# Level-4 scores copied by ScalarE, and the order of masks, weight splits and loads changed, in a fused recurrent attention and two MLPs

## The edit

1. Levels 4 and 5 (LV - 2 and LV - 1) are copied by ACT from both banks in one instruction. For level 4 these are four copies (two blocks, two groups of 16 keys), for level 5 two. This holds for all steps but step 0's first half, and DVE's masks of level 4 go. The counts of the semaphores masked and low_copied change with it, and the waits on them.
2. For the levels below 4 DVE does the mask before next_w.
3. split_hi(i + 3) stands inside both_signs(i), between pos and round_g, where it had stood after round_g. The tiles and their order are the same.
4. The loads of step 1's first half go out one after each of the weight tiles 8 to 13, in the order KU, RU, K, W, R, V.
5. In unit 0, make_ru for step 1's first half moves from tile 6 to tile 8.

```diff
--- before.py
+++ after.py
@@ -63,7 +63,7 @@
         return visits_at(N, 2 * f) + visits_at(N, 2 * f + 1)
 
 
-    U_AT = {N: (9, 6, 12) if N == 0 else (11, 11, 13) for N in range(NC - 1)}
+    U_AT = {N: (9, 8, 12) if N == 0 else (11, 11, 13) for N in range(NC - 1)}
 
 
     PLACES = (0, 1, 2, 3, 4, 5, 6, 7, 0, 1, 4, 5, 6, 7, 0, 1)
@@ -85,11 +85,14 @@
     def masked_at(c, l, g):
-        return 10 * g + 2 * (l + 1) if c == 0 else 20 * c + (2 * (g + 1) if l == 0 else 4 + 4 * l)
-
-    def low_at(c, g):
-        return 4 * (g + 1) if c == 0 else 8 * (c + 1)
+        return 10 * g + 2 * (l + 1) if c == 0 else 2 + 16 * c + (2 * (g + 1) if l == 0 else 4 + 4 * l)
+
+    def low_at(c, l, g):
+        if c:
+            return 12 * c + (6 if l == LV - 2 else 10)
+        return (8 if l == LV - 2 else 10) if g else 4
 
     def added_at(c, g, b):
         return 4 * c + 2 * g + b + 1 if c < NC - 1 else 4 * c + g + 1
@@ -230,10 +233,10 @@
         def emptied(engine, c, x):
             kind, l, gs = x
             g = gs[-1]
-            if kind == "L" and l < LV - 1:
+            if kind == "L" and (l < LV - 2 or l < LV - 1 and is_first(c, gs)):
                 engine.wait_ge(masked, masked_at(c, l, g))
             elif kind == "L":
-                engine.wait_ge(low_copied, low_at(c, g))
+                engine.wait_ge(low_copied, low_at(c, l, g))
             elif kind == "kk":
                 engine.wait_ge(kk_ready, 4 * c + 2 * (g + 1))
             elif kind == "kv":
@@ -320,14 +323,9 @@
                 for f in (5, 6, 7):
                     next_tile(f)
                 load_v(0, 1)
-                for f in range(8, 14):
+                for f, load_it in zip(range(8, 14), (load_ku, load_ru, load_k, load_w, load_r, load_v)):
                     next_tile(f)
-                load_k(1, 0)
-                load_ku(1, 0)
-                load_w(1, 0)
-                load_ru(1, 0)
-                load_v(1, 0)
-                load_r(1, 0)
+                    load_it(1, 0)
                 for f in range(14, NT):
                     next_tile(f)
                 load_k(1, 1)
@@ -439,16 +437,22 @@
                         act.wait_ge(r_kept, l)
                     nc.scalar.copy(halves(r_of[(l + 1) % 2], l)[0], halves(r_of[l % 2], l)[0]).then_inc(r_kept, 1)
 
+
                 def copy_low(c, x):
-                    gs = x[2]
+                    _, l, gs = x
                     p, n = pairs(gs)
-                    act.wait_ge(scored, scored_at(c, LV - 1, gs[-1]))
-                    act.wait_ge(masked, masked_at(c, LV - 2, gs[-1]))
-                    for a in range(2):
-                        for b in range(2):
-                            src = psum[pair_banks(c, x)[a]][TB * b:TB * b + 32, 0:n * 32]
-                            dst = A[TB * b:TB * b + 32, p:p + n, a, 32:64]
-                            nc.scalar.copy(dst, src.rearrange("p (q j) -> p q j", q=n)).then_inc(low_copied, len(gs))
+                    h = 1 << l
+                    act.wait_ge(scored, scored_at(c, l, gs[-1]))
+                    act.wait_ge(masked, masked_at(c, LV - 3, gs[-1]))
+                    at = pair_banks(c, x)[0]
+                    for b in range(2):
+                        for m in range(TB // 2 // h):
+                            key = TB * b + 2 * h * m
+                            src = banks[key:key + h, at * 512:(at + 2) * 512].rearrange("p (a c) -> p a c", a=2)[:, :, 0:n * 32]
+                            dst = A[key:key + h, p:p + n, :, (2 * m + 1) * h:(2 * m + 2) * h]
+                            nc.scalar.copy(dst.rearrange("p q a j -> p a q j"),
+                                           src.rearrange("p a (q j) -> p a q j", q=n)[:, :, :, m * h:(m + 1) * h]
+                                           ).then_inc(low_copied, len(gs))
 
                 def copy_kk(c, x):
                     g = x[2][0]
@@ -483,7 +487,7 @@
                         nc.scalar.copy(new[:, :, b], of_b).then_inc(s_added, 1)
 
                 def after(c, x):
-                    if x[0] == "L" and x[1] == LV - 1:
+                    if x[0] == "L" and x[1] >= LV - 2:
                         copy_low(c, x)
                     elif x[0] == "kk":
                         copy_kk(c, x)
@@ -508,6 +512,8 @@
                     h = psum[i % HR][:, 0:n]
                     nc.scalar.activation(neg[:, i % PR, 0:n], h, ACT.Relu, scale=-1.0)
                     nc.scalar.activation(pos[:, i % PR, 0:n], h, ACT.Relu).then_inc(relu_ready, 1)
+                    if 2 <= i and i + 3 < NT:
+                        split_hi(i + 3)
                     if i < ROUNDED:
                         round_g(i)
 
@@ -557,8 +563,6 @@
                     for f in range(NT):
                         if f < NT - 1:
                             activate(NT * N + f + 2)
-                        if N == 0 and f + 5 < NT:
-                            split_hi(f + 5)
                         for s in (2 * f, 2 * f + 1):
                             for c, x in visits_at(N, s):
                                 after(c, x)
@@ -717,9 +721,14 @@
                 def after(c, x):
                     kind, l, gs = x
                     if kind == "L":
+                        of_next = gs if l or c == 0 else BOTH
                         if l or gs[-1]:
-                            next_level(c, l, gs if l or c == 0 else BOTH)
-                        mask(c, x)
+                            next_k(c, l, of_next)
+                            next_r(c, l, of_next)
+                        if l < LV - 2:
+                            mask(c, x)
+                        if l or gs[-1]:
+                            next_w(c, l, of_next)
                     elif kind == "kv" and c == 0:
                         second_state(x)
                     elif kind == "kv":
@@ -796,7 +805,7 @@
                 next_level(0, LV - 2, (0,))
                 mask(0, FIRST[LV - 3])
                 low_first(FIRST[LV - 1])
-                dve.wait_ge(low_copied, low_at(0, 0))
+                dve.wait_ge(low_copied, low_at(0, LV - 1, 0))
                 mask(0, FIRST[LV - 2])
                 next_k(0, LV - 1, (0,))
                 split_lo(0)
@@ -904,8 +913,8 @@
                     g = x[2][0]
                     if c == 0:
                         pe.wait_ge(loaded_v[g], 16)
-                    pe.wait_ge(masked, masked_at(c, LV - 2, g))
-                    pe.wait_ge(low_copied, low_at(c, g))
+                    pe.wait_ge(masked, masked_at(c, LV - 2 if is_first(c, x[2]) else LV - 3, g))
+                    pe.wait_ge(low_copied, low_at(c, LV - 1, g))
                     at = pair_banks(c, x)
```

## The computation

```python
for t in range(S):
    kt, vt, rt, wt = (k[:, :, t], v[:, :, t], r[:, :, t], w[:, :, t])
    cur = np.einsum('bhd,bhe->bhde', u[None] * kt, vt)
    y[:, :, t] = np.einsum('bhd,bhde->bhe', rt, state + cur)
    state = wt[:, :, :, None] * state + np.einsum('bhd,bhe->bhde', kt, vt)
...
h = x @ w_in;  g = np.maximum(h, 0.0) + alpha * np.minimum(h, 0.0);  x = g @ w_out      # 384 -> 2048 -> 384
h = x @ w_in;  g = h * np.clip(h + 3.0, 0.0, 6.0) / 6.0;             return g @ w_out
```

## The kernel as it stood

| | |
|---|---|
| Median of 3 runs | 981.41 us (978.12 to 982.6) |
| The profiled execution's own time | 982.53 us |
| Span of its profile | 980.6 us |
| PE busy | 950.9 us (97%) |
| PEld busy | 795.1 us (81%) |
| DVE busy | 604.7 us (62%) |
| ACT busy | 293.5 us (30%) |
| POOL busy | 51.3 us (5%) |
| Mean granted clock of TensorE | 0.983 of 2.4 GHz |

### One profiled run, no edit

The page is one execution under the profiler, slowest core; times in us unless marked ns, Lnnn a source line. Parts: engine busy times, 40 slices in busy tenths (PEclk is TensorE's granted clock), DMA queues, the critical chain, the costliest instruction groups (busy, mean ns, idle before and its releaser), DMA issues.

```text
span 980.6 us, 23742 instructions
## 1 busy us (share of the span) xinstructions
PE 950.9 (97%) x10708; PEld 795.1 (81%) x10708; DVE 604.7 (62%) x917; ACT 293.5 (30%) x575; POOL 51.3 (5%) x38
## 2 busy tenths in 40 slices
PE   6889989999999999999999999999999999999998
PEld 4879887888888788878888888888888888888886
DVE  6767866873985578568646995544545355445443
ACT  5555135134323423351333322221222122212211
POOL 0000000000000000000003771000000000000000
PEclk7979899999999999999999999999999999999999
DMA  6773035015003300520004331010010010000000
GB/s 192 210 178 93 3 115 142 3 58 165 34 2 122 103 33 7 164 87 2 2 2 161 97 97 65 0 65 1 1 65 1 0 65 1 33 1 1 33 1 32
DMA packets 18740, 59.75 MB, mean 61 GB/s; under 512 B 2416, under 2 KB 2672, under 8 KB 18640
## 3 DMA queue, kind: packets, MB, share of 16 engines
q1 hardware_dynamic: 18640, 58.25, 19.6%
HBM read 48.80 MB, written 9.44 MB: 59 GB/s over the span
## 4 chain that ended last, share of the span: by engine, by line
PE 83%; DVE 9%; DMA 2%; issue 2%; ACT 2%; SPq 0%; DVEq 0%; ACTq 0%
PE banks L1002 36%; PE banks L987 35%; PE banks L871 6%; DMA A<-in_r_dram 2%; DVE pos L740 2%; DVE gh L744 2%; PE banks L920 1%; PE banks L897 1%; DVE gl L751 1%; PE banks L884 1%; PE banks L933 1%; DVE A L632 1%; DVE W L617 1%; PE banks L945 1%; DMA W<-in_w_dram 1%
## 5 line engine op out<-in xcount | busy, mean ns | idle before, releaser
L1002 PE MATMUL banks<-gh,wsp 128*128 128x512 f32 (+1 forms) x1248 | 400.6, 379 | 1.3 <-DVE y2T L782 1.3
L1002 PEld LDWEIGHTS banks<-gh,wsp 128*128 128x128 f32 x1248 | 232.6, 190 | 44.0 <-DVE gl L751 1.6
L1002 PE MATMUL banks<-gl,wsp 128*128 128x512 f32 (+1 forms) x624 | 234.1, 375 | 0.0
L756 DVE SCALAR_TENSOR_TENSOR pos<-pos,banks 128x512 f32<-128x512 f32 x96 | 66.0, 688 | 175.2 <-ACT pos L517 175.2
L987 PE MATMUL banks<-xh_even,wsp 128*128 128x512 f32 (+1 forms) x672 | 155.2, 367 | 0.6 <-ACT xh_even L475 0.3
L740 DVE SCALAR_TENSOR_TENSOR pos<-neg,minus_slopes,pos 128x512 f32<-128x512 f32 (+1 forms) x112 | 86.7, 774 | 109.0 <-ACT pos L510 108.9
L517 ACT ACTIVATE pos<-banks,three 128x512 f32<-128x512 f32 x96 | 66.3, 691 | 283.9 <-PE banks L987 283.9
L987 PE MATMUL banks<-xh_odd,wsp 128*128 128x512 f32 x576 | 148.2, 393 | 0.0
L1002 PEld LDWEIGHTS banks<-gl,wsp 128*128 128x128 f32 x624 | 118.8, 190 | 19.7
L987 PEld LDWEIGHTS banks<-xh_even,wsp 128*128 128x128 f32 x672 | 115.5, 192 | 20.8 <-ACT xh_even L475 0.9
L987 PEld LDWEIGHTS banks<-xh_odd,wsp 128*128 128x128 f32 x576 | 106.9, 188 | 22.3
(11 more groups left out here) (70 smaller groups left out, 640.7 us busy)
## 6 DMA issues: line engine op xcount, KB each, us to landing
stage<-in_w_dram SPq DMA_DIRECT2D x32, 384.0 KB, 3.3
K<-in_k_dram SPq DMA_DIRECT2D x12, 448.0 KB, 3.9
R<-in_r_dram SPq DMA_DIRECT2D x12, 448.0 KB, 6.9
W<-in_w_dram SPq DMA_DIRECT2D x12, 448.0 KB, 4.2
KU<-in_k_dram SPq DMA_DIRECT2D x11, 448.0 KB, 3.7
A<-in_r_dram SPq DMA_DIRECT2D x11, 448.0 KB, 6.0
V<-in_v_dram SPq DMA_DIRECT2D x12, 384.0 KB, 7.2
xin<-x_dram SPq DMA_DIRECT2D x6, 768.0 KB, 5.9
```

The lines of the kernel that those rows point to most:

```text
L756: nc.vector.scalar_tensor_tensor(out=pos[:, j], in0=pos[:, j], scalar=6.0, in1=psum[i % HR], op0=ALU.min, op1=ALU.mult).then_inc(g_ready, 1)
L1002: last = nc.tensor.matmul(psum[YBANK + window][:, 0:n], w_[a][:, window * 128:(window + 1) * 128], g_[b], start=(f == 0 and j == 0), stop= ...
```

## Timing with the edit

New time over old: 0.9905, so faster.

The changed kernel takes 971.38 us (median of 4 runs, 969.67 to 973.15), the kernel before 982.0 (4 runs beside them): a ratio of 0.9905, with a 95% interval of [0.9881, 0.9929] that lies wholly below 1. The forecast of 970.5 was 0.9 us low. The profiled execution took 972.92 us, 9.6 less than that of before, where 12.0 were worked out.

The account below looks back on a forecast made before the run. The prediction took PE as the bound nearly throughout, with gaps and lost clock to win only in units 0 and 1 (ceiling 22.6 us). 6.8 + 5.2 = 12.0 us off 982.53 gave 970.5 us, range 966 to 976.5.

Parts of the forecast that it names:

- Loads, make_ru: Unit 0: RU issued near 34 us, ACT's 3.13 us wait goes, tile 9 held at no cost, make_ru's 1.30 us off the path.
- Unit 0: 6.8 us worked out: 36 to 97 us: 4.6 us gained by kk's start, 2.2 more from kk, a result and kv at full clock.
- the split order: Unit 0: weight split ahead of rounding fills ACT's wait, making DVE 0.6 us earlier at level 2.
- What follows is PE's own work.: Unit 0 behind kk, a result and kv: only PE's own work follows, so the 6.8 us stay.
- Unit 1: 5.2 worked out: 97 to 168 us: earlier masks, ACT's copies and no half clock bring kk from 131.70 to 126.5, 5.2 us.
- as long as before: The stretch after unit 1: its length would not change.
- Level-4 copies: ACT, four of 16x512: 2.39 us together, upper bound 4.8; covered in steps 2 to 5, else 0.7 us late each.
- The clock's rival: Units 0 and 1: the clock still falls after new gaps of 1.2, 1.0 and 0.75 us; 973.5 to 976.5, chance 0.25.
- The slower rival: Level 5, five steps: ACT's level-4 copies become the bound, at 1.9 us per copy; 987 or more, chance 0.03.
- the others: DVE's queue takes the gain, 977 to 979 (0.08); RU no earlier, 978 to 981 (0.06); better, 965.5 to 967 (0.05).

Follow-up runs that it names:

- experiment 7: The changed kernel with only RU's load early, after weight tile 9; KU, K, W, R and V follow tile 13: 969.2 us, ratio 0.9887.
- e12: The kernel of experiment 7 (only RU's load early) with the weight splits after rounding again: ratio 0.9925, profiled 971.96 us.
- e1: The kernel before with the new load order and make_ru at tile 8, nothing else: ratio 0.9952, profiled 977.65 us.
- e5: The kernel before with the new load order alone, make_ru staying at tile 6: ratio 0.9959, profiled 978.55 us.
- e7: The changed kernel with w ahead of the masks again: ratio 0.9931, profiled 973.9 us.
- e3: The changed kernel with level 4 masked by DVE and level 5 in four copies, as before: ratio 0.9929, profiled 973.38 us.
- e8: The changed kernel with the weight splits after rounding again: ratio 0.9909, profiled 971.48 us.
- e4: The changed kernel with each of ACT's level-4 copies made twice, the first into memory nothing reads: ratio 0.9940, profiled 976.07 us.

## Looking back

### Why the prediction was right, point by point

- **Loads, make_ru.** Right in every part: held queue (KU's issue at 32.67 us), RU's issue, no wait of ACT, tile 9 not late. What had no term was the load on the DMA engines, and this is the step that cost most of what was missing. I had costed the six transfers at nothing because none of them was waited for; their cover was reckoned for their data alone, not for what else goes over the same engines.
- **Unit 0: 6.8 us worked out, 5.3 gained.** Level 2 came at 49.60 for 47.55, level 3 at 54.1 for 52.0, level 4 at 58.59 for 57.6, level 5 at 61.36 for 60.85, kk at 64.46 for 63.45. The 2.05 us at level 2 are the gap and the half clock behind it: the level-1 mask had ended at 47.3, as reckoned, when PE was still with the tile before. DVE's queue gave back half of it by kk: 1.0 us lost. Without the gap (experiment 7) A gained 7.4 us, more than my 6.8, as the split order is then worth about 2 us by e12 (A's 2.45 less the gap of 0.54) and not the 0.6 that I had given it at level 2.
- **"What follows is PE's own work."** Wrong by 0.5 us: y waits 0.56 us for DVE's state (second_state), which empties its bank. With PE 5 us earlier, DVE's 1.01 us for it came to light.
- **Unit 1: 5.2 worked out, 5.18 gained.** The starts were right to 0.1 us, except level 4, which came 0.3 earlier. Some 3.0 us of it are the half clock, which e1 and e5 were spared in B without any edit in unit 1; the other 2.2 are shorter gaps, and e7 and e3 give their parts: 1.0 us for w behind the masks (2.05 with the half clock that came there), 1.5 for level 4 on ACT.
- **Behind unit 1: "as long as before".** Wrong by 1.2 us in this profile. The A transfer of step 2's first half was issued at 134.40 (before: 145.10) and took 7.9 us instead of 6.7; make_ru waited 1.60 us for it and the y copies stood behind it on ACT. It varies: e8 has the same loads and no such wait (C 39.32).
- **Level-4 copies.** The nearest row was the price (578 ns), partitions gave nothing; with twice the work they are about 0.2 us late in each of steps 2 to 5.
- **Sum.** 12.0 - 1.0 - 0.5 - 1.2 = 9.3, against 9.6 in the profile. That the median came within 0.9 us of the forecast is in part luck: the profiled execution missed it by 2.4 us, and whether the clock falls behind a gap moves a stage by 1 to 3 us.
- **Rivals.** The clock's rival was half right: a short stretch in unit 0, but after a gap that it didn't name, and none in unit 1. The slower rival asked for 1.9 us per copy; doubling the copies cost 1.1 us in unit 0, 1.8 in unit 1 and 0.9 behind them. None of the others shows.

### What to carry to other kernels



### What the runs showed of the hardware

- PE can stop in the middle of a run of ready matmuls, for 1.1 to 2.3 us, when the DMA share is above 1.0; in e5, at 0.93 over 40 to 44 us, it was 0.17 us, in e12, at 0.82 over 38 to 42, 0.54. In each of these PE went on 1.3 to 1.6 us after a 16 KB packet of the instruction queue q8 had landed.
- The length of a gap alone doesn't decide on the clock. It fell to half (1.2 GHz) after 1.42 us (before), 1.43 (e7) and 1.77 (after), and stayed at full speed after 1.39 (e3), 1.43 (e1), 1.84 (e3), 1.95 (e8) and even 2.08 (e4). The Trainium skill (TensorE: Matmul & The Clock Gate, "Why this matters for your kernels") asks to avoid gaps of more than about 3 us; the three drops here came after less than 2.
- ACT's copies of the scores went by the columns: 578 ns for 16 x 512, as for 32 x 512 before, 1007 ns for 32 x 1024, and 0.54 us from one to the next where several follow each other.
